# Attention values summed in passes of 512 columns instead of 256, with two buffers of transposed probabilities

**Profile.** One profiled execution on the slowest core, in us unless ns is written; L12 is line 12 of the kernel. 1 busy time (PEld: TensorE's weight loads), 2 busy tenths in 40 slices (PEclk: granted clock), 3 DMA queues, 4 the chain that ended last, 5 costly groups with the idle time before them and its releaser, 6 DMA issues.

```text
span 2681.9 us, 42560 instructions
## 1 busy us (share of the span) xinstructions
PE 2658.3 (99%) x13346; PEld 2254.1 (84%) x13346; DVE 2098.5 (78%) x2772; ACT 1919.0 (72%) x2497; POOL 2028.8 (76%) x1904
## 2 busy tenths in 40 slices
PE   8999999999999999999999999999999999999999
PEld 7999999977888888888888888888888888888887
DVE  7888888877777777777777777777777777777775
ACT  4777777777777777777777777777777777777776
POOL 3887677568787878777777778787778777777773
PEclk9999999999999999999999999999999999999999
DMA  7323222200000000000000000000000000000000
GB/s 201 71 47 84 67 48 47 57 20 5 16 16 8 16 8 16 8 16 8 16 8 16 8 16 14 9 16 8 16 8 16 8 16 8 16 8 16 12 9 12
DMA packets 219124, 67.65 MB, mean 25 GB/s; under 512 B 202448, under 2 KB 203088, under 8 KB 218192
## 3 DMA queue, kind: packets, MB, share of 16 engines
q1 hardware_dynamic: 218032, 67.07, 10.9%
q10 hardware_dynamic: 1056, 0.13, 0.0%
HBM read 42.01 MB, written 25.17 MB: 25 GB/s over the span
## 4 chain that ended last, share of the span: by engine, by line
PE 97%; DVE 1%; POOL 1%; ACT 1%; DMA 0%; issue 0%; SPq 0%; POOLq 0%
PE psum L569 31%; PE psum L570 31%; PE psum L571 31%; PE psum L709 5%; POOL g_lo L554 0%; PE psum L668 0%; DMA kv_all<-in_kv 0%; ACT g_hi L906 0%; ACT turns L856 0%; DVE probs_t_lo L1009 0%; PE psum L630 0%; DVE neg_max L993 0%; POOL g_hi L551 0%; DVE g L1088 0%; DVE x_lo L1016 0%
## 5 line engine op out<-in xcount | busy, mean ns | idle before, releaser
L554 POOL TENSOR_TENSOR g_lo<-g,g_hi 128x512 fp32r<-128x512 f32 x768 | 1123.2, 1463 | 67.6 <-ACT g_hi L906 7.2
L1097 DVE TENSOR_TENSOR g_lo<-g,g_hi 128x1024 fp32r<-128x1024 f32 (+1 forms) x396 | 599.5, 1514 | 430.6 <-ACT g L901 425.3
L551 POOL CAST g_hi<-g 128x512 fp32r<-128x512 f32 x754 | 533.2, 707 | 359.9 <-DVE g L1088 359.9
L899 ACT ACTIVATE g_hi<-psum 128x1024 fp32r<-128x1024 f32 (+1 forms) x396 | 398.0, 1005 | 435.4 <-PE psum L571 435.4
L569 PE MATMUL psum<-g_hi,w_lo 128*128 128x512 f32 x1536 | 599.5, 390 | 6.1 <-POOL g_lo L554 5.5
L569 PE MATMUL psum<-x_hi,w_lo 128*128 128x512 f32 x1536 | 601.7, 392 | 0.9 <-ACT g L901 0.7
L571 PE MATMUL psum<-x_hi,w_hi 128*128 128x512 f32 x1536 | 598.1, 389 | 0.0
L570 PE MATMUL psum<-x_lo,w_hi 128*128 128x512 f32 x1536 | 598.0, 389 | 0.0
L570 PE MATMUL psum<-g_lo,w_hi 128*128 128x512 f32 x1536 | 597.6, 389 | 0.0
L571 PE MATMUL psum<-g_hi,w_hi 128*128 128x512 f32 x1536 | 597.6, 389 | 0.0
L1088 DVE TENSOR_TENSOR g<-psum,g 128x512 f32<-128x512 f32 x768 | 490.5, 678 | 5.8 <-ACT g L892 5.8
(11 more groups left out here) (78 smaller groups left out, 3037.6 us busy)
## 6 DMA issues: line engine op xcount, KB each, us to landing
x_dram<-x_out SPq DMA_DIRECT2D x48, 256.0 KB, 2.3
x_raw<-x_dram SPq DMA_DIRECT2D x48, 256.0 KB, 2.8
out<-y_blocks SPq DMA_DIRECT2D x190, 64.0 KB, 2.3
q_blocks<-in_q SPq DMA_DIRECT2D x188, 64.0 KB, 2.2
kv_all<-in_kv SPq DMA_DIRECT2D x4, 1536.0 KB, 11.5
kv_all<-in_kv SPq DMA_DIRECT2D x5, 1024.0 KB, 8.9
w_raw<-in_moe_w_in SPq DMA_DIRECT2D x2, 1024.0 KB, 7.2
kv_all<-in_kv SPq DMA_DIRECT2D x2, 512.0 KB, 14.8
```

The costliest lines, as they stand in the source:

```text
L551: nc.gpsimd.tensor_copy(g1_hi[p % 4][:, t], g1[p % 4][:, t]).then_inc(g1_hi_ready, 1)
L554: nc.gpsimd.tensor_tensor(g1_lo[p % 4][:, t], g1[p % 4][:, t], g1_hi[p % 4][:, t].bitcast(F32), ALU.subtract).then_inc(g1_lo_ready, 1)
L899: nc.scalar.activation(g2_hi[p % 2][:, t], h2[buffer2(j)][:, t], ACT.Silu, scale=GELU)
L1097: nc.vector.tensor_tensor(g2_lo[p % 2][:, t], g2[p % 2][:, t], g2_hi[p % 2][:, t].bitcast(F32), ALU.subtract).then_inc(g2_lo_ready, 1)
```

**Old kernel.**

| what | value |
|---|---|
| time, median of 3 runs | 2,683.49 us |
| the profiled execution: its own time, its span | 2,683.63 us, 2,681.9 us |
| TensorE (PE) busy | 2,658.3 us, 99% of the span |
| VectorE (DVE), ScalarE (ACT), GpSimd (POOL) busy | 2,098.5, 1,919.0, 2,028.8 us |
| share of TensorE in the chain that ended last | 97% |
| granted TensorE clock | 1.00 |
| attention | from about 35 us to about 574 us |
| networks | from about 576 us on: six groups of 1,536 passes of 512 columns (9,216), 389 to 392 ns each |

**Task.**

```python
kv_pool = kv.reshape(B, H // r, r, W // r, r, C).mean(axis=(2, 4))   # B=2, H=384, W=32, r=4, C=128
k = v = kv_pool.reshape(B, -1, C) @ w_sr                             # 768 keys of 128
s = scale * (q @ k.transpose(0, 2, 1))
a = np.exp(s - s.max(-1, keepdims=True))
a /= a.sum(-1, keepdims=True) + 1e-09
x = (a @ v).reshape(B * S, D)                                        # 24576 x 128
h = x @ w1_in;  x2 = (h * np.cos(h)) @ w1_out                        # d_ff 2048
h = x2 @ w2_in; out = (h * (1.0 / (1.0 + np.exp(-1.702 * h)))) @ w2_out
```

**Change tried.** A whole chunk's values are summed in 18 passes of 512 columns. The four tiles of the following chunk hold 5, 4, 5 and 4 of them (`VALUES`). As a chunk's transposed probabilities are now read during all of the next chunk, they have two buffers, one for even and one for odd chunks; the odd one lies in another place for each sequence (over part of `w_lo`, and over the pooled rows and the first sequence's keys). The finished sum is copied out in the first tile of a chunk (before: the third), and ScalarE rounds the next queries in the third tile (before: the fourth). Behind the last tile a whole chunk's values are left (before: half a chunk), and the third up-projection of the networks is put into the middle of them.

```diff
--- before.py
+++ after.py
@@ -70,6 +70,7 @@
 
 
     KH = KT // 2
+    VALUES = (0, 5, 9, 14, 3 * KT)
     PIECE = KEYS // 2
     WP = WB // 2
     V_PIECES = (slice(0, 4), slice(4, KT))
@@ -119,6 +120,7 @@
         return t
 
     w_hi = put("w_hi", [P, 4 * F], F32R)
+    w_lo_at = place[0]
     w_lo = put("w_lo", [P, 4 * F], F32R)
     ident = put("ident", [P, P], F32)
     half_pi = put("half_pi", [P, 1], F32)
@@ -161,17 +163,35 @@
     place[0] = q_t_at
     q_lo = [put(f"q_lo{n}", [P, TOK], F32R) for n in range(2)]
     probs = [put(f"probs{n}", [P, KEYS], F32) for n in range(4)]
-    probs_t_hi = put("probs_t_hi", [P, KT, TOK], F32R)
-    probs_t_lo = put("probs_t_lo", [P, KT, TOK], F32R)
-    pooled = put("pooled", [HB, WB, C], F32)
-    pooled_t = put("pooled_t", [P, KEYS], F32)
-    k_hi = [put(f"k_hi{b}", [P, KEYS], F32R) for b in range(B)]
-    k_lo = [put(f"k_lo{b}", [P, KEYS], F32R) for b in range(B)]
-    v_hi = [put(f"v_hi{b}", [P, KT, C], F32R) for b in range(B)]
-    v_lo = [put(f"v_lo{b}", [P, KT, C], F32R) for b in range(B)]
     neg_max = put("neg_max", [P, SUB], F32)
     total = put("total", [P, SUB], F32)
     inverse = put("inverse", [P, SUB], F32)
+    k_hi, k_lo, v_hi, v_lo = [None] * B, [None] * B, [None] * B, [None] * B
+
+    def put_keys(b):
+        k_hi[b] = put(f"k_hi{b}", [P, KEYS], F32R)
+        k_lo[b] = put(f"k_lo{b}", [P, KEYS], F32R)
+        v_hi[b] = put(f"v_hi{b}", [P, KT, C], F32R)
+        v_lo[b] = put(f"v_lo{b}", [P, KT, C], F32R)
+
+    def put_probs_t(name):
+        return (put(f"probs_t_hi{name}", [P, KT, TOK], F32R),
+                put(f"probs_t_lo{name}", [P, KT, TOK], F32R))
+
+    put_keys(1)
+    probs_t_even = put_probs_t("_even")
+    early = place[0]
+    pooled = put("pooled", [HB, WB, C], F32)
+    pooled_t = put("pooled_t", [P, KEYS], F32)
+    put_keys(0)
+    place[0] = early
+    probs_t_odd = [None, put_probs_t("_odd1")]
+    place[0] = w_lo_at + 4 * F
+    probs_t_odd[0] = put_probs_t("_odd0")
+
+    def probs_t(b, c):
+
+        return probs_t_odd[b] if c % 2 else probs_t_even
 
     place[0] = shared
     g2, g2_lo, g2_hi, x2_hi, x2_lo = [], [], [], [], []
@@ -604,15 +624,17 @@
                                    k_hi[b][:, a:z], k_lo[b][:, a:z], True, True)
                 last.then_inc(scores_ready, 1)
 
-            def sum_values(b, half, part):
-
-                at = slice(half * 2 * P, (half + 1) * 2 * P)
-                for t in range(part * KH, (part + 1) * KH):
-                    last = product(x1_ps[:, at], v_hi[b][:, t, :], v_lo[b][:, t, :],
-                                   probs_t_hi[:, t, at], probs_t_lo[:, t, at],
-                                   t == 0, t == KT - 1)
-                if half == 1 and part == 1:
-                    last.then_inc(values_summed, 1)
+            def sum_values(b, c, first, last):
+
+                hi, lo = probs_t(b, c)
+                for n in range(first, last):
+                    t, part = divmod(n, 3)
+                    w = v_lo[b] if part == 0 else v_hi[b]
+                    x = lo if part == 1 else hi
+                    done = nc.tensor.matmul(x1_ps, w[:, t, :], x[:, t, :],
+                                            start=n == 0, stop=n == 3 * KT - 1)
+                if last == 3 * KT:
+                    done.then_inc(values_summed, 1)
 
             def transpose_first():
 
@@ -711,15 +733,13 @@
                         last.then_inc(probs_transposed, 1)
 
 
-                    if j < 2:
-                        if not (b == 0 and static and c == 0):
-                            sum_values(b - 1 if static and c == 0 else b, 1, j)
-                    else:
-                        if j == 2 and not (b == 0 and static and c == 0):
-                            pe.wait_ge(x1_ready, c + b * CB)
-                        if final and static and s == 2:
+                    if not (b == 0 and static and c == 0):
+                        if j == 0 and not (b == 0 and static and c == 1):
+                            pe.wait_ge(x1_ready, c + (b * CB - 1))
+                        if final and static and s == SUB:
                             pe.wait_ge(piece_lo_ready, 4)
-                        sum_values(b, 0, j - 2)
+                        sum_values(b - 1 if static and c == 0 else b, p // SUB + 1,
+                                   VALUES[j], VALUES[j + 1])
                     if not final and static and s in pieces:
                         n = pieces[s]
                         if n == 0:
@@ -731,8 +751,10 @@
                             pe.wait_ge(piece_lo_ready, n - 2)
                         key_piece(n, piece1_ps)
             pe.wait_ge(probs_lo_ready, B * SB * 2)
-            for part in range(2):
-                sum_values(B - 1, 1, part)
+            pe.wait_ge(x1_ready, CHUNKS - 1)
+            sum_values(B - 1, CHUNKS - 1, 0, VALUES[2])
+            up1(2, 2, 0)
+            sum_values(B - 1, CHUNKS - 1, VALUES[2], 3 * KT)
 
             def down1(i, p, c):
 
@@ -784,7 +806,7 @@
                     last.then_inc(y2_summed, 1)
 
             for r, p in steps(pe, SLOTS2, BODY, HEAD2, TAIL2):
-                if within(r, p, 0) and not (isinstance(r, int) and r * BODY + p < 2):
+                if within(r, p, 0) and not (isinstance(r, int) and r * BODY + p < 3):
                     up1(r * BODY + p, p, r * 2 + p // PAIRS)
                 if within(r, p, DOWN2):
                     down2(r * BODY + (p - DOWN2), (p - DOWN2) % BODY, r * 2 + (p - DOWN2) // PAIRS)
@@ -862,18 +884,17 @@
                 for r, p in steps(act, SB, ROUND, 2 * ROUND, 10):
                     s, static = r * ROUND + p, isinstance(r, int)
                     c, j = r * 2 + p // SUB, p % SUB
-                    if j == 2 and not (b == 0 and static and c == 0):
-                        before = b * CB - 1 + (p // SUB)
-                        store_x1(c + (b * CB - 1), before % 2,
-                                 None if b == 0 and static and c <= 2
-                                 else r + before // 2)
+                    if j == 0 and not (b == 0 and static and c < 2):
+                        store_x1(c + (b * CB - 2), p // SUB,
+                                 None if b == 0 and static and c < 4
+                                 else r + (b * CB // 2 - 1))
                     if final and static and s == SB - 1:
                         count_turns(0, 0)
                         nc.scalar.activation(silu_probe[:, :], half_pi[:, :], ACT.Silu)
                     for h in range(2):
                         act.wait_ge(probs_transposed, s * 2 + (b * SB * 2 + 1 + h))
                         nc.scalar.activation(
-                            probs_t_hi[:, h * KH:(h + 1) * KH, j * P:(j + 1) * P],
+                            probs_t(b, p // SUB)[0][:, h * KH:(h + 1) * KH, j * P:(j + 1) * P],
                             probs_ps[h].rearrange("p (t k) -> p t k", t=KH),
                             ACT.Copy).then_inc(probs_hi_ready, 1)
                     if b == 0 and static and s == 0:
@@ -882,10 +903,12 @@
 
 
                         exponentials(s + (b * SB + 2), (j + 2) % SUB, (p + 2) % 4)
-                    if j == 3 and not (final and static and c + 2 >= CB):
+                    if j == 2 and not (final and static and c + 2 >= CB):
                         split_queries(c + (b * CB + 2), p // SUB)
                     if not final and static and s in pieces:
                         key_piece(1, pieces[s], piece1_ps)
+
+            store_x1(CHUNKS - 2, 0, CHUNKS // 2 - 1)
 
             def cosine(i, p):
                 act.wait_ge(angle_ready, i + 1)
@@ -1001,14 +1024,14 @@
                                         piece_of(hi, n).bitcast(F32),
                                         ALU.subtract).then_inc(piece_lo_ready, 1)
 
-            def lower_probabilities(s, j):
+            def lower_probabilities(s, j, hi, lo):
 
                 for h in range(2):
                     at = slice(h * KH, (h + 1) * KH), slice(j * P, (j + 1) * P)
                     dve.wait_ge(probs_hi_ready, s * 2 + (1 + h))
-                    nc.vector.tensor_tensor(probs_t_lo[:, at[0], at[1]],
+                    nc.vector.tensor_tensor(lo[:, at[0], at[1]],
                                             probs_ps[h].rearrange("p (t k) -> p t k", t=KH),
-                                            probs_t_hi[:, at[0], at[1]].bitcast(F32),
+                                            hi[:, at[0], at[1]].bitcast(F32),
                                             ALU.subtract).then_inc(probs_lo_ready, 1)
 
             def split_x1(c, n):
@@ -1053,7 +1076,9 @@
                     s, static = r * ROUND + p, isinstance(r, int)
                     c, j = r * 2 + p // SUB, p % SUB
                     if not (b == 0 and static and s == 0):
-                        lower_probabilities(s + (b * SB - 1), (j - 1) % SUB)
+                        lower_probabilities(s + (b * SB - 1), (j - 1) % SUB,
```

(4 more changed lines are left out.)

**Outcome.** The edit hardly moved the run time (-0.16%).

| | before | after |
|---|---|---|
| time, median | 2,683.45 us (20 runs, 2,682.79 to 2,683.63) | 2,679.11 us (20 runs, 2,678.68 to 2,679.37) |
| ratio after / before | | 0.9984, 95% interval 0.9978 to 0.9989 |
| span of the profiled execution | 2,681.9 us | 2,677.1 us |
| TensorE busy, passes | 2,658.3 us, 13,346 | 2,651.0 us, 12,482 |

The kernel is 4.3 us (0.16%) faster, and the interval leaves out 1. The predicted 2,678.0 us is 1.1 us off and the range (2,673.5 to 2,682.5 us) holds the time. There are 864 passes fewer (13,346 - 12,482), which is 48 chunks of 18.

What follows compares the result with a forecast made beforehand. TensorE was taken to bound attention; 4 to 5 us from longer passes, perhaps another 4, put at 6 us saved, with 0.5 us counted lost at the seam, gave 2,678.0 us, range 2,673.5 to 2,682.5.

Steps and rivals of the forecast that it cites:

- The bound: Attention stage: TensorE, busy 100.00 of 100 us, bounds the kernel; only its work and what could make it wait count.
- The size of the steady gain: Values in attention: 4 to 5 us over 48 chunks, another 4 if long runs reach 0.2285 a pass; put at 6.
- The extra at the head of each tile: First values pass of each tile, behind the transposes: the same 0.09 us extra with passes of 512 columns.
- The half chunk moved to the seam: Before the networks: about 2.2 us of values moves there from the start, part absorbed in TensorE's gaps, 0.5 us lost.
- The start: Start of attention: half a chunk of values, about 2.2 us, leaves it; no separate gain was given.
- The narrow cover for the copy of a sum: First tile of a chunk: the 589 ns store must end before the values; scores and transposes cover it narrowly.
- the way to the other side: Attention: VectorE and ScalarE miss the shorter tiles, TensorE waits 0.25 us per chunk, 12 us in all, giving 2,690 us.
- The second buffer removes no wait: Transposed probabilities in attention: their second buffer removes no wait that shows; no gain was counted.

**Why the prediction was right or wrong.**

The time came out within the range (2,679.1 us against 2,678.0), and the direction was right. The change of 0.16% lies in the class "within 0.2%", to which the prediction gave 0.39, less than the 0.52 for a larger gain. That the sum came so near is in part luck: two of its terms were off in opposite directions, the steady gain was larger than said, and the loss at the seam, where attention gives way to the networks, was five times as large.

- **The bound.** The prediction said that only TensorE's own passes count in attention. That held: TensorE was busy for 100.00 of 100 us before and after, and no wait of TensorE came back in every chunk. The main cause of the gain is that the same columns go through in half as many passes: with everything else of the change kept but the passes cut to 256 columns again, the kernel took 2,686.3 us instead of 2,678.9, a chunk 11.12 us instead of 10.96. That is 7.4 us for 864 passes, 8.6 ns each; a weight load goes with each pass, and what of the 8.6 ns is the load's is not shown. The Trainium skill, page "TensorE: Matmul & The Clock Gate", section "Wait — 56ns, not 53.3ns?", states a fixed cost of about 2.5 ns for each pass at full clock; by it an estimate for 864 passes is 2.2 us. The direction agrees; the measured size is over three times that, and the measurement decides.
- **The size of the steady gain.** Said: 4 to 5 us from 0.238 against 0.233 us (two passes of 256 columns against one of 512, read from the scores), and perhaps 4 more if long runs reach the 0.2285 us of the networks; 6 in all. Measured: 7.0 us between tile 8 and tile 191. Two short passes take 0.239 us and a long one 0.231, so the difference is 8 ns and not 5; the values give 0.14 us a chunk. The scores behind them became 0.02 us a chunk shorter, which no term had. The 0.2285 us was the whole network stage divided by its passes, waits included; in an unbroken stream the starts there are 0.227 us apart, and the values' passes, in runs of four and five, did not reach that on average. Here the mechanism was right and the two terms together were sized about 1 us too small.
- **The extra at the head of each tile.** Said: 0.09 us, the same with long passes. Measured: 0.082 before, 0.083 after.
- **The half chunk moved to the seam.** Said: part of its 2.2 us falls into TensorE's gaps there, and 0.5 us is lost. This step failed. From the last transposes to the end the kernel took 2.5 us more. The gaps were not free room: they were waits for ScalarE, VectorE and GpSimd, which need their input early. The prediction counted only TensorE's time there and not what the other engines wait for. ScalarE stood in program order before the copy of the last sum for 3.93 us (1.23 before), the last 2 us of them with the next network step's input ready. With that copy put one step later, and nothing else changed, the kernel took 2,677.3 us, 1.6 us less. Of the 1.0 us that was left, TensorE's own extra work explains the most: with the extra half chunk (nine of the last 18 passes) left out on top, it took 2,676.4 us, another 0.9 less, 0.7 of it behind the last transposes. What the new wait of 0.8 us for the copy of the last sum but one costs is not shown.
- **The start.** The prediction named the work taken away there but gave no gain for it. The trace gives 0.2 us over the first eight tiles for 2.1 us of passes taken away, as TensorE then waited for VectorE's remainders (0.80 us once) and GpSimd's scaled probabilities.
- **The narrow cover for the copy of a sum, and the way to the other side.** Said: the scores and transposes just cover it, and if ScalarE and VectorE missed the shorter tiles it would cost 0.25 us a chunk. Measured: no wait for the copy in the steady part, one of 0.8 us behind the last tile. VectorE's extra work on the queries falls into the tiles with five passes, which are longer (2.86 us each in the median, against 2.64 and 2.61 for those with four); that this is why no wait arose is plausible and not tested.
- **The second buffer removes no wait.** That held. With short passes and the second buffer, tiles 8 to 191 took 514.4 us, the kernel before 514.2. In this order of work it is what makes a pass over 512 columns possible, and it brings nothing by itself.

**What to carry to other kernels.**

Where TensorE is the bound and a sum is made in half-width passes, full-width passes are worth some nanoseconds for each pass saved (8.6 here, with a weight load for each pass), which shows only because there were 864 of them. Such a merge lengthens the pipeline by half a stage, so look at both its ends: work taken from a start that is bound by other engines wins little (0.2 us of 2.1 here), and work added at the end also holds up every engine that waits in order for its result (ScalarE for 3.93 us here). After moving work across a seam, go through each in-order engine there and ask which instruction waits for the moved work while the input of the one behind it is already there.

**What the hardware showed that was not expected.**

The pace of passes of 512 columns is not one number at the same granted clock of 1.00. In the kernel before, the scores in attention ran at 0.233 us a pass, while in an unbroken stream of the networks the starts are 0.227 us apart. The difference lies in what stands just before. Timeline of TensorE, kernel before: the third and fourth up-projections, twelve passes of 512 columns behind a run of passes of 256, and the pass after them:

```profile
573.62 0.40 PE L569 MATMUL psum<-x_hi,w_lo 128*128 128x512 f32 x1
...
575.01 0.39 PE L569 MATMUL psum<-x_hi,w_lo 128*128 128x512 f32 x1
...
576.37 0.39 PE L569 MATMUL psum<-g_hi,w_lo 128*128 128x512 f32 x1
```

The first six passes take 1.39 us, the next six, the same instructions on other data, 1.36. The kernel after has no short passes here, but a wait:

```profile
564.35 0.47 PE L634 MATMUL psum<-probs_t_hi_odd,v_lo 128*128 128x512 f32 x1 [0.78 <-ACT x_out L838]
564.65 0.40 PE L634 MATMUL psum<-probs_t_lo_odd,v_hi 128*128 128x512 f32 x1
...
565.80 0.39 PE L634 MATMUL psum<-probs_t_hi_odd,v_lo 128*128 128x512 f32 x1
...
569.88 0.39 PE L589 MATMUL psum<-x_hi,w_lo 128*128 128x512 f32 x1
```

Behind the first pass, five take 1.15 us (564.65 to 565.80), 0.230 each; the next 18 take 4.08 us, 0.227 each. So here, behind short passes and behind a wait alike, some five long passes ran slower by about 2% before the pace settled. In attention a tile's values and scores are short runs between groups of transposes. The scores take 1.052 us behind short value passes, before the change and again with the short passes put back, and 1.046 on average behind long ones. In one tile of the kernel after they take 1.03:

```profile
152.16 0.39 PE L589 MATMUL psum<-k_hi,q_lo 128*128 128x512 f32 x1
...
153.19 0.81 PE L731 MATMUL psum<-ident,probs 128*128 128x128 f32 x6
```

What makes the first passes of a run slower, these runs do not show.
